# Spectral filter and two MLPs in fp32: batch 0's tokens on other partitions from two queues, and last tokens and stores ahead of the inverse transform's reads

**Profile.** The page is one execution under the profiler, slowest core; times in us unless marked ns, Lnnn a source line. Parts: engine busy times, 40 slices in busy tenths (PEclk is TensorE's granted clock), DMA queues, the critical chain, the costliest instruction groups (busy, mean ns, idle before and its releaser), DMA issues.

```text
span 1156.6 us, 15288 instructions
## 1 busy us (share of the span) xinstructions
PE 1132.6 (98%) x5026; PEld 917.9 (79%) x5026; DVE 752.0 (65%) x1197; ACT 677.8 (59%) x1202; POOL 75.2 (7%) x112
## 2 busy tenths in 40 slices
PE   7979999999999999999999999999999999999998
PEld 2346888788887888888888888888888888888887
DVE  0637677778787777567565567565667565678665
ACT  3636566567766666566555556555556555556654
POOL 0524400002200000000000000000000000000000
PEclk9989999999999999999999999999999999999999
DMA  9979866556556655533545344545344544433430
GB/s 299 370 244 314 289 242 222 177 201 196 189 208 209 242 196 187 180 138 135 199 164 188 126 146 150 198 164 183 113 160 151 183 169 169 147 138 128 183 118 35
DMA packets 67491, 215.42 MB, mean 186 GB/s; under 512 B 6452, under 2 KB 30804, under 8 KB 66932
## 3 DMA queue, kind: packets, MB, share of 16 engines
q1 hardware_dynamic: 64612, 205.32, 51.4%
q0 software_dynamic: 1824, 8.32, 2.0%
q10 hardware_dynamic: 976, 0.80, 0.2%
HBM read 169.98 MB, written 44.43 MB: 185 GB/s over the span
## 4 chain that ended last, share of the span: by engine, by line
PE 92%; DMA 3%; DVE 2%; ACT 2%; issue 1%; SPq 1%; DVEq 0%; ACTq 0%
PE pre L1558 16%; PE pre L1559 16%; PE pre L1560 16%; PE acc L1558 13%; PE acc L1559 13%; PE acc L1560 13%; PE pre L1522 2%; PE pre L1482 2%; DMA b_main<-a_scratch 1%; DMA filt_bg<-filt_dram 1%; DMA c_early<-b_main 1%; DMA x_fg<-x_dram 0%; ACT pre L977 0%; PE acc L1529 0%; DVE sig L1368 0%
## 5 line engine op out<-in xcount | busy, mean ns | idle before, releaser
L1558 PE MATMUL pre<-area,ups 128*128 128x512 f32 (+1 forms) x840 | 327.4, 390 | 4.1 <-DVE prod_bg L1220 1.6
L1559 PE MATMUL pre<-area,ups 128*128 128x512 f32 (+1 forms) x840 | 324.3, 386 | 0.0
L1560 PE MATMUL pre<-area,ups 128*128 128x512 f32 (+1 forms) x840 | 324.2, 386 | 0.0
L1131 ACT CAST ring<-sig 128x512 fp32r<-128x512 f32 (+1 forms) x336 | 205.0, 612 | 192.0 <-DVE sig L1368 192.0
L1558 PE MATMUL acc<-ring,downs 128*128 128x512 f32 (+1 forms) x672 | 259.8, 387 | 1.3 <-DVE ring L1374 1.0
L1560 PE MATMUL acc<-ring,downs 128*128 128x512 f32 (+1 forms) x672 | 259.3, 386 | 0.0
L1559 PE MATMUL acc<-ring,downs 128*128 128x512 f32 (+1 forms) x672 | 259.2, 386 | 0.0
L1374 DVE TENSOR_TENSOR ring<-sig,ring 128x512 fp32r<-128x512 f32 (+1 forms) x336 | 226.4, 681 | 7.5 <-ACT ring L1131 0.2
L1344 DVE TENSOR_TENSOR pre<-pre,p_sb 128x512 f32<-128x512 f32 (+1 forms) x120 | 82.6, 688 | 217.0 <-PE pre L1560 212.6
L1368 DVE TENSOR_TENSOR sig<-sig,pre 128x512 f32<-128x512 f32 (+1 forms) x252 | 167.7, 672 | 37.0 <-ACT sig L1123 32.9
L1558 PEld LDWEIGHTS pre<-area,ups 128*128 128x128 f32 x840 | 157.7, 188 | 40.6 <-DVE pre L1344 2.8
(11 more groups left out here) (104 smaller groups left out, 650.1 us busy)
## 6 DMA issues: line engine op xcount, KB each, us to landing
ups<-up_scratch SPq DMA_DIRECT2D x100, 896.0 KB, 4.6
downs<-down_scratch SPq DMA_DIRECT2D x70, 512.0 KB, 5.2
up_scratch<-ups SPq DMA_DIRECT2D x20, 896.0 KB, 5.5
down_scratch<-downs SPq DMA_DIRECT2D x14, 512.0 KB, 4.1
filt_bg<-filt_dram SPq DMA_DIRECT2D x12, 512.0 KB, 6.4
x_fg<-x_dram SPq DMA_DIRECT2D x15, 384.0 KB, 8.0
raws<-w_dram SPq DMA_DIRECT2D x16, 256.0 KB, 4.8
out_dram<-o_sb POOLq DMA_DIRECT2D x8, 512.0 KB, 4.4
```

Of the source, the lines that this page charges most:

```text
L1131: nc.scalar.copy(ring(q, pos)[0][:, 0:w], sig[:, pos, 0:w]).then_inc(gh_ready, 1)
L1558: nc.tensor.matmul(dst, wh, h, start=start, stop=False, skip_group_check=onto)
L1559: nc.tensor.matmul(dst, wh, l, start=False, stop=False, skip_group_check=onto)
L1560: return nc.tensor.matmul(dst, wl, h, start=False, stop=stop, skip_group_check=onto)
```

**Old kernel.**

| | us |
|---|---|
| median of 3 runs | 1158.18 (1156.36 to 1159.96) |
| the profiled execution | 1158.39 |
| its span | 1156.6 |
| PE busy in the span | 1132.6 (98%) |
| DVE, ACT, POOL busy | 752.0, 677.8, 75.2 |

**Task.**

```python
X = np.fft.rfft(x, axis=1)                       # x: 2 x 3008 x 256
y = np.fft.irfft(X * (filt_r + 1j * filt_i)[None], n=3008, axis=1)
t = y.reshape(6016, 256)
t = (1 / (1 + np.exp(-(t @ w_gate))) * (t @ w_val)) @ w_out        # 256 -> 1536 -> 256
h = t @ w_in                                                       # 256 -> 2048
out = (h * (1 / (1 + np.exp(-1.702 * h)))) @ w_out2                # 2048 -> 256
```

**Change tried.**

- Batch 0's tokens, which lay on partitions 0 to 95, lie on partitions 4r + s with s = 0, 1, 2, zeroed beforehand by VectorE and GpSimd. Each of the nine pieces is loaded by three DMAs, two issued by SyncE and one by ScalarE's queue. `mats` gets a fifth block, `mat_a` in that order of rows, and stage A of batch 0 multiplies all 128 partitions by it.
- ScalarE issues the other constants and `sign` behind its nine loads of tokens.
- Behind the filters' loads, batch 1's token pieces 6 and 7 and all stores of `c_early` are issued ahead of the four reads of `d_in`.
- One filler product in front of stage D instead of two; it waits for C's evictions, not for stage A's.
- The first group of down products starts with block A instead of D. Two VectorE operations change place by a step or less.

```diff
+X_SETS = 3
+X_ZEROED = [("dve", 1), ("dve", 2), ("pool", 1), ("dve", 3), ("pool", 2), ("dve", 4), ("pool", 3), ("dve", 5), ("pool", 4)]
-FILLERS = 2
+FILLERS = 1
@@ feed_order
+    if q == 0:
+        return BLOCK_A, BLOCK_D, BLOCK_C, BLOCK_B
@@ sum_place
-    return {2: (4, 2), 4: (5, 6)}.get(g, ()) if late else ()
+    return {2: (4, 2), 4: (5,), 6: (6,)}.get(g, ()) if late else ()
@@ fourier_constants
+    mat_a0 = np.zeros((P, P))
+    rows = np.arange(2 * ROWS)
+    mat_a0[4 * (rows % 32) + rows // 32] = mat_a[0:2 * ROWS]
+        def first_x(s, i0, i1):
+            n = NH // X_PIECES
+            return (x_fg[s:P - 3 + s:4, 0, i0:i1, :],
+                    x_rows[i0 // n, 32 * s:32 * s + 32, i0 % n:i0 % n + i1 - i0, 0, :])
@@ sync, load_x
-                sp.dma_start(x_fg[0:2 * ROWS, b, i0:i1, :],
-                             x_rows[i0 // n, :, i0 % n:i0 % n + i1 - i0, b, :]).then_inc(x_loaded[b][p], 16)
+                if b == 0:
+                    if X_ZEROED[p][0] == "dve":
+                        sp.wait_ge(x_zeroed_dve, X_ZEROED[p][1])
+                    else:
+                        sp.wait_ge(x_zeroed_pool, X_ZEROED[p][1])
+                    for s in (0, 2):
+                        dst, src = first_x(s, *X_FIRST[p])
+                        sp.dma_start(dst, src).then_inc(x_loaded[0][p], 16)
+                else:
+                    sp.dma_start(x_fg[0:2 * ROWS, b, p * n:(p + 1) * n, :], x_rows[p, :, :, b, :]
+                                 ).then_inc(x_loaded[b][p], 16)
@@ sync, the list
             for p in range(len(C_PIECES)):
                 store_c_early(p)
-                if p < 3:
+                if p < 4:
                     load_x(1, p + 3)
-                if p == 3:
-                    sp.wait_ge(d_zeroed, 1)
-                    load_first_d(0, 2)
-                if p == 4:
-                    load_first_d(1, 2)
-            for p in (6, 7):
-                load_x(1, p)
-            load_first_d(2, 1)
-            load_first_d(3, 1)
+            load_x(1, 7)
+            sp.wait_ge(d_zeroed, 1)
+            for piece, stores in enumerate((2, 2, 1, 1)):
+                load_first_d(piece, stores)
@@ gpsimd
+            nc.gpsimd.memset(idle_fg[:, :], 0.0).then_inc(zeroed, 1)
+            for i0 in (4, 12, 20, 28):
+                nc.gpsimd.memset(x_fg[:, 0, i0:i0 + 4, :], 0.0).then_inc(x_zeroed_pool, 1)
             nc.gpsimd.memset(d_in[:, :, :], 0.0).then_inc(d_zeroed, 1)
@@ scalar
-            act.dma_start(mats[:, 0, :], mats_in[:, 0:P]).then_inc(mat_a_loaded, 16)
-            act.dma_start(mats[:, 1:4, :], mats_in[:, P:4 * P].rearrange("p (m n) -> p m n", m=3)
+            act.dma_start(mats[:, 4, :], mats_in[:, 4 * P:5 * P]).then_inc(mat_a_loaded, 16)
+            for p, (i0, i1) in enumerate(X_FIRST):
+                if X_ZEROED[p][0] == "dve":
+                    act.wait_ge(x_zeroed_dve, X_ZEROED[p][1])
+                else:
+                    act.wait_ge(x_zeroed_pool, X_ZEROED[p][1])
+                dst, src = first_x(1, i0, i1)
+                act.dma_start(dst, src).then_inc(x_loaded[0][p], 16)
+            act.dma_start(mats[:, 0:4, :], mats_in[:, 0:4 * P].rearrange("p (m n) -> p m n", m=4)
                           ).then_inc(mats_loaded, 16)
             act.dma_start(sign[:, :], sign_in).then_inc(sign_loaded, 16)
             act.wait_ge(sign_loaded, 16)
@@ vector
-            nc.vector.memset(idle_fg[:, :], 0.0).then_inc(zeroed, 1)
+            for i0, i1 in ((0, 2), (2, 4), (8, 12), (16, 20), (24, 28)):
+                nc.vector.memset(x_fg[:, 0, i0:i1, :], 0.0).then_inc(x_zeroed_dve, 1)
@@ vector, step 0
                 if n == 0:
+                    sum_of_first(6)
                     low_of_first(3)
-                    sum_of_first(6)
@@ tensor, the list
-            for _ in range(3):
-                nc.tensor.matmul(acc[:, 0, :], idle_fg[:, 0:P], idle_fg[:, :], start=True, stop=True)
+            for bank in (1, 2, 1):
+                nc.tensor.matmul(pre[:, bank, :], idle_fg[:, 0:P], idle_fg[:, :], start=True, stop=True)
             pe.wait_ge(mat_a_loaded, 16)
-            for a in range(A_CHUNKS + 2):
+            for a in range(A_CHUNKS):
                 stage_a(a)
             pe.wait_ge(mats_loaded, 16)
+            for late in range(2):
+                stage_a(A_CHUNKS + late)
...
             for late in range(6, A_CHUNKS):
                 stage_a(A_CHUNKS + late)
-            pe.wait_ge(late_act, len(LATE_ACT))
-            pe.wait_ge(late_dve, len(LATE_DVE))
-            for n in range(FILLERS):
-                bank = 1 + n % 2
-                nc.tensor.matmul(pre[:, bank, :], mat_b, flat(mats[:, 0:4, :]), start=True, stop=True)
+            pe.wait_ge(c_evac, BC_CHUNKS)
+            for _ in range(FILLERS):
+                nc.tensor.matmul(c_bank(0), mat_b, flat(mats[:, 0:4, :]), start=True, stop=True)
             stage_d(1, 0)
```

More of the change, by code:

```diff
@@ L363, in fourier_constants @@
                 mat_d[d_partition(k, 2 * h + q), h * M2:(h + 1) * M2] = back[q, k]
-    return np.concatenate([mat_a, mat_b, mat_c, mat_d], axis=1).astype(np.float32)
+    mat_a0 = np.zeros((P, P))
+    rows = np.arange(2 * ROWS)
+    mat_a0[4 * (rows % 32) + rows // 32] = mat_a[0:2 * ROWS]
+    return np.concatenate([mat_a, mat_b, mat_c, mat_d, mat_a0], axis=1).astype(np.float32)
 def frequency_map():
@@ L426, in spectral_mlp @@
         mats_place = place[0]
-        mats = at("mats", [4, P])
+        mats = at("mats", [5, P])
         ups_place = place[0]
@@ L493, in spectral_mlp @@
         fft = acc[:, 2:4, :]
-        mat_a = mats[0:2 * ROWS, 0, 0:2 * SLOTS]
+        mat_a, mat_a0 = mats[0:2 * ROWS, 0, 0:2 * SLOTS], mats[:, 4, 0:2 * SLOTS]
         mat_b, mat_c = mats[:, 1, :], mats[:, 2, :]
@@ L583, in spectral_mlp @@
         zeroed, d_zeroed = sem("zeroed"), sem("d_zeroed")
+        x_zeroed_dve, x_zeroed_pool = sem("x_zeroed_dve"), sem("x_zeroed_pool")
         x_loaded = [[sem(f"x_loaded{b}_{p}") for p in range(n)] for b, n in enumerate((len(X_FIRST), X_PIECES))]
@@ L681, in load_x @@
                 n = NH // X_PIECES
-                i0, i1 = X_FIRST[p] if b == 0 else (p * n, (p + 1) * n)
-                sp.dma_start(x_fg[0:2 * ROWS, b, i0:i1, :],
-                             x_rows[i0 // n, :, i0 % n:i0 % n + i1 - i0, b, :]).then_inc(x_loaded[b][p], 16)
+                if b == 0:
[9 more added lines that the diff above has]
+                                 ).then_inc(x_loaded[b][p], 16)
             def load_filt(p):
@@ L1467, in stage_a @@
                 else:
-                    pe.wait_ge(x_loaded[b][[i0 <= i < i1 for i0, i1 in X_FIRST].index(True)], 16)
+                    pe.wait_ge(x_loaded[b][[i0 <= i < i1 for i0, i1 in X_FIRST].index(True)], 16 * X_SETS)
                 if late < 2 and a >= 4:
@@ L1481, in stage_a @@
                         pe.wait_ge(late_dve, LATE_DVE.index(late - 3) + 1)
-                nc.tensor.matmul(pair(a_bank(a)[0:2 * SLOTS, :]), mat_a, x_fg[0:2 * ROWS, b, i:i + 2, :],
-                                 start=True, stop=True).then_inc(a_done, 1)
+                if b:
+                    nc.tensor.matmul(pair(a_bank(a)[0:2 * SLOTS, :]), mat_a, x_fg[0:2 * ROWS, b, i:i + 2, :],
+                                     start=True, stop=True).then_inc(a_done, 1)
+                else:
+                    nc.tensor.matmul(pair(a_bank(a)[0:2 * SLOTS, :]), mat_a0, x_fg[:, b, i:i + 2, :],
+                                     start=True, stop=True).then_inc(a_done, 1)
             def stage_b(j):
```

**After the run.** New time over old: 0.9961, so close to no change.

| | before | after |
|---|---|---|
| median of 7 runs, us | 1158.98 (1156.36 to 1160.64) | 1153.46 (1152.75 to 1156.63) |
| span of the profiled execution, us | 1156.6 | 1151.6 |
| PE busy, us | 1132.6 | 1128.6 |

The kernel is faster: the ratio of the times is 0.9961, with a 95% interval of 0.9949 to 0.9973, so 3 to 6 us.

A forecast was written before the change was run, and what follows sets the result against it. From about 82 us on PE was taken to bound the kernel, so only the transform in front could move. The terms -8.5 - 0.8 + 2.5 = -6.8 us gave 1151.5 us, between 1147.5 and 1156.0.

The forecast's parts named there:

- The late tokens and fillers: Between stages C and D: earlier tokens save 7.5 us, one filler less and no eviction wait 0.98 + 0.87; 8.5 kept.
- The loss in front: Stage A: first eviction waits for `sign` until about 11 us, PE stops after four chunks; 2.5 us lost, inherited by later stages.
- That the spread over partitions and queues gives nothing: Stage A: spreading tokens over partitions gains nothing, as the stage ran on PE's time.
- The clock: Stage A: stop halves the clock for twelve chunks, 10 us more; with late D data it ends at 1162 us; slower 0.06.
- The MLPs: Down products: starting with block A, whose split is ready before D's, may give 0.8 us.
- The sum: Whole kernel: -8.5 - 0.8 + 2.5 = -6.8 us, to 1151.5 us; faster by over 0.3% 0.77, within 0.3% 0.17.

**Why the prediction was right in its verdict, and which terms missed.**

The main cause of the gain is the order of DMAs in SyncE's list. In the kernel before, the last tokens of batch 1 were issued behind reads of `d_in` that wait for stores; PE stood 4.36 us for them and then ran eight instructions in 6.66 us, at 0.83 us each where 0.44 is the full clock. With that order changed alone in the kernel before, 1152.0 us were measured against 1157.4 (0.9955, interval 0.9938 to 0.9971), the wait was 0.40 us and stage D began at 71.4 instead of 77.1 us. Against it stands the new placement of batch 0's tokens, a loss: alone in the kernel before it took 8.6 us more, and the changed kernel without it took 1148.2 us, 9.2 less than before, where the whole change gains 5.5.

- The late tokens and fillers: the prediction put the wait for tokens and the half clock behind it at 7.5 us, one filler product less and no wait for evictions at 1.85, and kept 8.5 of these 9.3. The mechanism was right and the size too large. With the order alone, stage D began 5.8 to 6.3 us earlier. With one filler less and no wait for evictions it began at 70.43 us instead of 71.38, 0.95 us: 6.9 us in all. The 1.85 us did not come whole, as D's data then landed last and PE waited 0.93 us for `d_in`. Of the 7.5, a wait of 0.40 us stayed, and in two other traces with the old order the half clock cost 2.1 us and not 3.1, behind waits of 4.8 and 5.1 us.
- The loss in front: predicted as one stop of 2.5 us, with ScalarE's first eviction held until about 11 us by `sign`, issued behind nine token loads. The direction, the engine and the cause of the first eviction's delay were right. The size was not: the eviction came at 13.15 us, as `sign` went out at 8.07 us instead of near 6 and took 4.5 us to be used. The failed step is the price of an issue, which made the term 2.5 us where batch 0's part of stage A ended 4.3 us late: a token load was taken at 0.46 us, the time of a small constant, and took 0.66 (nine in 5.95, and `mats` 0.60 behind them). The kernel before already showed that price, in SyncE's list:

```profile
0.75 5.88 SPq L683 DMA_DIRECT2D x_fg<-x_dram  x9
```

  That tokens could also be late was left out. PE stopped 1.45 us for them, but before its four banks were full, so this cost nothing beside the eviction; with `sign` issued first, the fifth chunk started at 10.98 us, by the trace when its tokens had landed. By stage D 3.6 us of the 4.3 were left (73.99 us against 70.43 without the placement).
- That the spread over partitions and queues gives nothing: this holds in the kernel as built. From 0 to 10 us the DMA engines moved 187 GB/s after the change and 218 before, at a busy share of 0.63 against 0.84. By the Trainium skill, "DMA: Bandwidth & Descriptors", section "Rules for kernel authors", DMAs spread over the issuing engines run on the same 16 DMA engines, and it only saves issue time. The trace agrees as far as it goes: no more bytes came through in that stretch with two queues than with one. Here not even issue time was saved, since three DMAs stand for one: the 18 issues of SyncE took 12.05 us where nine took 5.88. The spread over partitions was never timed apart from the split into three DMAs.
- The clock: the way in which it could have ended slower was that the stop in stage A halves the clock for the chunks behind it. In the profiled execution of the changed kernel it did not: behind a stop of 2.38 us, 24 instructions took 10.51 us, 0.44 each. With the placement alone the stop was 3.98 us, and it partly did: the 24 took 11.92 us, at 0.91 of full over the first 20 us.
- The MLPs: the prediction gave 0.8 us to starting the first down products with block A. In the traces this is worth about 0.6 us, 1072.7 against 1072.1 us of MLPs. A term was missing: one of two VectorE sums was moved away from ahead of the background product on which TensorE waited, 1.6 us in three waits. With that sum moved alone the waits were gone and the MLPs took 1072.7 instead of 1074.2 us in the traces; the medians, 0.7 us apart with an interval from 0 to 2, do not settle the size.
- The sum: predicted -8.5 - 0.8 + 2.5 = -6.8 us. By the runs it is about -6.9 - 2.1 + 4.3 = -4.7 us (-5.4 with the 3.6 us of stage D in place of the 4.3), the ratio of 0.9961 is -4.5 us of 1158, and the profiled spans differ by 5.0. That the total came out near is in part luck: three errors of 1.3 to 1.8 us partly cancelled; the predicted 1151.5 us lies 2.0 below the measured 1153.46.

What stays open: how much of the placement's loss is `sign` and how much the rest of it. With `sign` issued ahead of the tokens, the trace shows batch 0's part of stage A ending 2.9 us earlier and the MLPs beginning 2.0 us earlier, but the median is still 4.2 us above that of the kernel without the placement, and the gain on before, 0.41%, is that of the whole change, 0.39%. In that trace SyncE's stores of stage A, which stand behind its 18 token loads, did not keep up: A ended 2.9 us earlier, but the first reads of stage B were issued only 0.83 us earlier.

**What to carry to other kernels.**

In an in-order list of DMAs, a read that must wait for a store holds every load behind it: put loads that wait for nothing ahead, and count, beside the stop, the half clock that can follow it (here 4.36 us and another 3.1). Splitting a load over a compute engine's queue puts all its issues ahead of that engine's own first work: find what that engine waits for (here a 12 KB constant) before putting nine DMAs ahead of it, and take the price of an issue from a row of the same kind of load. When a change moves several things, time each part alone: here one part took back about half of what the others gained.

**What the runs showed of the hardware.**

- Token pieces in thirds did not come sooner to the consumer: PE waited 1.45 us for them where it had not waited. The DMA issues of the kernel before and then the kernel after, 0 to 16 us (KB each, median us from issue to landing):

```profile
x_fg<-x_dram SPq DMA_DIRECT2D x8, 384.0 KB, 7.6
...
sign<-sign_dram ACTq DMA_DIRECT2D x1, 12.0 KB, 4.2
```

```profile
x_fg<-x_dram SPq DMA_DIRECT2D x14, 128.0 KB, 3.8
x_fg<-x_dram ACTq DMA_DIRECT2D x7, 128.0 KB, 3.5
...
sign<-sign_dram ACTq DMA_DIRECT2D x1, 12.0 KB, 4.5
```

  Each third lands in half the time of a whole piece, but two of them are issued one after the other from SyncE at 0.67 us each.
- A 12 KB load took 4.5 us to land behind the tokens and 1.8 us when issued ahead of them on the same queue. It was 4.2 us in the kernel before, where nine token loads were being issued from the other queue.
- Nearly the same instructions began stage B at 29.68 us in one profiled execution and at 31.1 to 31.5 us in four others. A difference of 2 us between two traces is not yet a finding.
- In all eight traces the granted clock was 0.50 of full at the start of stage B, after 7 to 10 us without matmuls; after the change it was 0.50 from 30 to 40 us, the whole stretch. These are two windows of the kernel after (us, busy time of each engine with its instructions, PEclk, DMA share, GB/s):

```profile
30.00:40.00 10.00, 4.32 (x5) 1.79 (x6) 0.90 (x2) 1.61 (x3) 0.00 (x0) 0.50 1.03 341
40.00:50.00 10.00, 10.00 (x24) 4.18 (x23) 7.99 (x18) 9.07 (x18) 6.58 (x6) 1.00 1.05 406
```

  By the Trainium skill, "TensorE: Matmul & The Clock Gate", section "What's actually happening", the throttled state is the default and activity releases it. The trace agrees: the clock fell to 1.2 GHz while PE waited for stage B's rows and was back at 2.4 GHz, 1.00, from 40 us on, with PE busy since 35.68 us.
